# Writing the first tile's outputs straight to their rows of x, with padded values, in an attention and two-MLP kernel

**Profile.** The page is one execution under the profiler, slowest core; times in us unless marked ns, Lnnn a source line. Parts: engine busy times, 40 slices in busy tenths (PEclk is TensorE's granted clock), DMA queues, the critical chain, the costliest instruction groups (busy, mean ns, idle before and its releaser), DMA issues.

```text
span 942.6 us, 14046 instructions
## 1 busy us (share of the span) xinstructions
PE 906.0 (96%) x5102; PEld 738.5 (78%) x5102; DVE 868.4 (92%) x1017; ACT 673.0 (71%) x848; POOL 148.0 (16%) x134
## 2 busy tenths in 40 slices
PE   8587999999999999999999999999999999999997
PEld 6465778887788878888878878888888888888886
DVE  8559999999999999999889999999999999999996
ACT  5469987888768888887898898565655555655553
POOL 1123322222222222223232221000000000000000
PEclk9888999999999999999999999999999999999999
DMA  9956542233222223230204394010010010000000
GB/s 265 266 150 169 115 95 65 71 75 77 77 56 55 88 56 87 70 87 18 84 25 143 101 204 82 34 67 1 1 67 1 1 68 0 34 1 1 34 1 33
DMA packets 43204, 68.94 MB, mean 73 GB/s; under 512 B 4864, under 2 KB 26368, under 8 KB 43136
## 3 DMA queue, kind: packets, MB, share of 16 engines
q1 hardware_dynamic: 38672, 56.97, 21.1%
q0 software_dynamic: 3888, 10.62, 6.6%
q10 hardware_dynamic: 576, 0.46, 0.2%
HBM read 49.16 MB, written 9.44 MB: 62 GB/s over the span
## 4 chain that ended last, share of the span: by engine, by line
PE 61%; DVE 18%; issue 6%; ACT 5%; SPq 4%; DMA 3%; POOL 1%; DVEq 0%; ACTq 0%; POOLq 0%
PE PS L426 10%; PE PS L428 10%; PE PS L427 10%; PE PS L446 9%; PE PS L448 9%; PE PS L447 9%; DVE T L854 3%; SPq L246 3%; DVE T L864 3%; DVE GL L869 2%; DVE T L818 2%; DMA LD<-akq 2%; DVE T L846 2%; DVE SM L788 1%; POOL T L207 1%
## 5 line engine op out<-in xcount | busy, mean ns | idle before, releaser
L426 PE MATMUL PS<-X,WH 128*128 128x512 f32 x576 | 230.1, 400 | 19.8 <-DMA X<-GL 14.3
L428 PE MATMUL PS<-X,WL 128*128 128x512 f32 x576 | 225.8, 392 | 0.0
L427 PE MATMUL PS<-X,WH 128*128 128x512 f32 x576 | 225.7, 392 | 0.0
L446 PE MATMUL PS<-GH,WH 128*128 128x512 f32 x570 | 222.8, 391 | 2.5 <-DVE GL L869 1.6
L447 PE MATMUL PS<-GL,WH 128*128 128x512 f32 x570 | 222.2, 390 | 0.0
L448 PE MATMUL PS<-GH,WL 128*128 128x512 f32 x570 | 222.0, 389 | 0.0
L600 ACT ACTIVATE GH<-T 128x1024 fp32r<-128x1024 f32 x96 | 101.5, 1057 | 135.3 <-DVE T L864 135.0
L207 POOL TENSOR_TENSOR T<-T 128x512 f32<-128x512 f32 x96 | 123.6, 1291 | 363.2 <-DVE T L854 129.7
L426 PEld LDWEIGHTS PS<-X,WH 128*128 128x128 f32 x576 | 108.9, 189 | 45.3 <-issue 19.5
L446 PEld LDWEIGHTS PS<-GH,WH 128*128 128x128 f32 x570 | 107.3, 188 | 26.7 <-DVE GL L869 3.0
L428 PEld LDWEIGHTS PS<-X,WL 128*128 128x128 f32 x576 | 108.9, 189 | 23.4
(11 more groups left out here) (79 smaller groups left out, 1022.1 us busy)
## 6 DMA issues: line engine op xcount, KB each, us to landing
RAW<-w SPq DMA_DIRECT2D x27, 384.0 KB, 7.0
WL<-w POOLq DMA_DIRECT2D x27, 384.0 KB, 6.1
LD<-akq SPq DMA_DIRECT2D x20, 448.0 KB, 4.1
X<-XA SPq DMA_DIRECT2D x42, 144.0 KB, 2.7
x<-XO SPq DMA_DIRECT2D x6, 768.0 KB, 3.9
QK<-x SPq DMA_DIRECT2D x6, 768.0 KB, 4.4
LD<-akq SPq DMA_DIRECT2D x20, 224.0 KB, 4.6
V<-v SPq DMA_DIRECT2D x21, 192.0 KB, 4.5
```

The lines of the kernel that those rows point to most:

```text
L426: e.matmul(h, WH[:, f, wk], XH[:, b, k, :], start=k == 0, stop=False)
L427: e.matmul(h, WH[:, f, wk], XL[:, b, k, :], start=False, stop=False)
L428: last = e.matmul(h, WL[:, f, wk], XH[:, b, k, :], start=False, stop=k == KT - 1)
L446: e.matmul(bank[j], WH[:, f, wj], GH[:, b, :], start=start, stop=False)
```

**Old kernel.**

- time, median of 3 (lowest, highest): 946.83 us (946.49, 948.04)
- the profiled execution: time, span: 944.36 us, 942.6 us
- TensorE busy: 906.0 us (96%)
- VectorE busy: 868.4 us (92%)
- ScalarE busy: 673.0 us (71%)
- GpSimd busy: 148.0 us (16%)
- mean granted clock: 0.989

**Computes.**

```python
# attention: 4 batches, 8 heads, 768 tokens, head size 48
for t in range(S):
    state = alpha[:, :, t, :, None] * state + np.einsum('bhd,bhe->bhde', k[:, :, t], v[:, :, t])
    y[:, :, t] = np.einsum('bhd,bhde->bhe', q[:, :, t], state)
# x: 3072 tokens x 384; d_ff 2048
h = x @ w_in
g = (a[0] + a[1]*h + a[2]*h**2 + a[3]*h**3) / (1 + |b[0]|*|h| + |b[1]|*h**2 + 1e-6)
x2 = g @ w_out
h = x2 @ w_in2
out = (h * np.tanh(np.log1p(np.exp(h)))) @ w_out2
```

**Patch.** For the first tile (steps 0 to 3), the outputs of the heads of pair 3 are computed as slices of 16 rows placed behind the 48 rows of the six other heads, so that one bank holds 3 x 128 rows in the order of x. Values and carried state of pair 3 are padded with 16 zero columns in front of each slice (GpSimd makes VP, VectorE DP), a matmul of zeros opens the bank, and the high and low parts are written into X directly. Block 0 waits for `x_low` and not for layings. The order of rows, and with it the host's order of the input weights and the layings of later tiles (8 transfers where there were 6), is new. The queue's order of loads, the number of weights split before the blocks (6 for 7), and the place of block 0 in TensorE's program change too: it now stands ahead of the scores of step 4.

```diff
--- before.py
+++ after.py
@@ -33,9 +33,11 @@
 FREE = BLOCKS - FB
-AT_ONCE = 7
-LATER = {4: (9, 10, 11), 5: (12, 13, 14, 15)}
-SPLITS1 = {2: (7,), 3: (8,), 5: (9,), 7: (10, 11), 9: (12,), 11: (13, 14), 13: (15,)}
+AT_ONCE = 6
+LATER = {4: (11, 12, 13), 5: (14, 15)}
+Q = 16
+LAID = 8
+SPLITS1 = {2: (6,), 3: (7, 8), 5: (9,), 7: (10, 11), 9: (12,), 11: (13, 14), 13: (15,)}
 SPLITS2 = {86: (0,), 88: (1,), 90: (2,), 92: (3,), 94: (4, 5), 96: (6, 7), 98: (8, 9), 100: (10, 11), 102: (12, 13),
...
@@ -150,22 +153,19 @@
         Y4 = Y.rearrange("p (a n) -> p a n", a=PAIRS)
-        def outputs(c):
-            if 0 < c < SPT:
-                return (GH, GH, GL)[c - 1][:, (0, 2, 0)[c - 1]:(2, 4, 2)[c - 1], :].rearrange(
-                    "p a (j s n) -> p (a j) s n", j=2, s=2)
-            return XA[:, :, :, :]
+        Y3 = Y4[:, 0:KT, :]
+        spare = 3 * (EARLY - 1) * TILE + (EARLY - VB) * D_MODEL
+        VP = T[:, spare:spare + SPT * 4 * KT * Q].rearrange("p (c i k n) -> p c i k n", c=SPT, i=2, k=KT)
+        DP = T[:, spare + SPT * 4 * KT * Q:spare + (2 * SPT + 1) * 2 * KT * Q].rearrange("p (k n) -> p k n", k=KT)
+        ZEROS = GL[0:2 * Q, GB - 1, 0:KT * STEP]
 
...
             b, t = (c // SPT) % 2, slice((c % SPT) * STEP, (c % SPT + 1) * STEP)
-            xa = outputs(c)
             for i, p in HALVES:
-                yield X[i * DH:(i + 1) * DH, b, :, :, t], xa[p:p + DH, 0:KT, :, :]
-                yield X[2 * DH:P, b, i, :, t], xa[p:p + 32, KT, :, :]
-                yield X[2 * DH + 16 * i:2 * DH + 16 * (i + 1), b, 2, :, t], xa[p + 32:p + DH, KT, :, :]
+                yield X[p:p + DH, b, :, :, t], XA[p:p + DH, 0:KT, :, :]
+                for k in range(KT):
+                    yield X[p + DH:p + ODD, b, k, :, t], XA[p + k * Q:p + (k + 1) * Q, KT, :, :]
 
@@ -182,6 +182,16 @@
             e.memset(CA[:, 5:6], 2.0).then_inc(S["consts"], 1)
+
+            e.memset(ZEROS[:, :].bitcast(F32), 0.0).then_inc(S["zeros"], 1)
+            e.memset(DP[:, :, :], 0.0).then_inc(S["state_zeros"], 1)
+            e.memset(VP[:, :, :, :, :], 0.0).then_inc(S["pad_zeros"], 1)
+            e.wait_ge(S["pad_zeros"], 1)
+            for c in range(SPT):
+                e.wait_ge(*values_arrived(c))
+                e.tensor_copy(VP[:, c, :, :, Q:2 * Q],
+                              values(c)[:, KT * 2 * DH:D_MODEL].rearrange("p (i k n) -> p i k n", i=2, k=KT)).then_inc(
+                                  S["v_padded"], 1)
 
@@ -242,7 +252,7 @@
                 e.wait_ge(S["x_low"], c + 1)
-                for to, of in itertools.islice(x_place(c), 3 if c == SPT - 1 else 6):
+                for to, of in x_place(c):
                     e.dma_start(to.bitcast(F32), of.bitcast(F32)).then_inc(S["x_laid"], 16)
@@ -274,15 +284,11 @@
             load_kq(5)
-            lay_x(0)
             load_w(0, 6)
-            lay_x(1)
-            load_w(0, 7)
-            lay_x(2)
-            lay_x(3)
+            load_v(5)
+            for f in range(7, 11):
+                load_w(0, f)
             load_alpha(6)
-            load_v(5)
-            load_w(0, 8)
             for c in range(SPT, STEPS):
@@ -383,13 +389,53 @@
 
+            def clear_y():
+                e.matmul(Y[:, 0:KT * STEP], ZEROS[:, 0:P], ZEROS[:, :], start=True, stop=False)
+
+            def y_begin_at_rows(c):
+                if not carries(c):
+                    return
+                e.wait_ge(S["decayed_state"], carried(c))
+                e.wait_ge(S["state_padded"], carried(c))
+                e.wait_ge(S["decayed_q"], c + 1)
+                e.wait_ge(S["x_low"], c)
+                clear_y()
+                for k in range(KT):
+                    for i, p in HALVES:
+                        e.matmul(Y3[p:p + DH, k, :], DC[p:p + DH, k, :], QK[p:p + DH, c % 2, k, :],
+                                 start=False, stop=False)
+                for k in range(KT):
+                    for i, p in HALVES:
+                        m = e.matmul(Y3[p + 2 * Q:p + 4 * Q, k, :], DP[p:p + DH, k, :], QK[p:p + DH, c % 2, KT, :],
+                                     start=False, stop=False)
+                m.then_inc(S["y_begun"], 1)
+
+            def y_end_at_rows(c):
+                e.wait_ge(S["masked0"], c + 1)
+                e.wait_ge(S["masked1"], c + 1)
+                e.wait_ge(*values_arrived(c))
+                e.wait_ge(S["v_padded"], c + 1)
+                if carries(c):
+                    e.wait_ge(S["y_begun"], carried(c))
+                else:
+                    clear_y()
+                for k in range(KT):
+                    for i, p in HALVES:
+                        e.matmul(Y3[p + 2 * Q:p + 4 * Q, k, :], VP[:, c, i, k, :], SM[:, i, KT, :],
+                                 start=False, stop=False)
+                for k in range(KT):
+                    for i, p in HALVES:
+                        m = e.matmul(Y3[p:p + DH, k, :], values(c)[:, (2 * k + i) * DH:(2 * k + i + 1) * DH],
+                                     SM[:, i, k, :], start=False, stop=k == KT - 1)
+                m.then_inc(S["y_made"], 1)
+
             def y_end(c):
...
                     e.wait_ge(S["y_begun"], carried(c))
-                elif c:
+                else:
                     e.wait_ge(S["x_low"], c)
@@ -402,7 +448,10 @@
                     e.wait_ge(s_wl[f], 16)
-                    e.wait_ge(S["x_laid"], 96 * (i + 1) * SPT)
+                    if i:
+                        e.wait_ge(S["x_laid"], 16 * LAID * SPT * i)
+                    else:
+                        e.wait_ge(S["x_low"], SPT)
                     if n >= FREE + 5:
@@ -455,20 +504,22 @@
             keep_warm(6)
-            for c in range(SPT + 1):
+            e.wait_ge(S["zeros"], 1)
+            for c in range(SPT):
                 scores(c)
-                y_begin(c)
+                y_begin_at_rows(c)
+                keep_warm((4, 0, 0, 0)[c])
                 if c == SPT - 1:
-                    y_end(c)
+                    y_end_at_rows(c)
                     new_state(c)
-                elif c < SPT:
+                else:
                     new_state(c)
-                    y_end(c)
-                if c < SPT:
-                    transpose_k(c + 1)
-                    keep_warm((4, 3, 3, 10)[c])
-            keep_warm(4)
+                    y_end_at_rows(c)
+                transpose_k(c + 1)
+                keep_warm((5, 3, 3, 1)[c])
             block_in(0)
+            scores(SPT)
+            y_begin(SPT)
             block_in(1)
@@ -539,14 +590,18 @@
 
+            def x_high_at_rows(c):
+                e.wait_ge(S["y_made"], c + 1)
+                e.activation(XH[:, 0, :, c * STEP:(c + 1) * STEP], Y3, ACT.Copy).then_inc(S["x_high"], 1)
+
             def x_high(c):
...
                 e.wait_ge(S["y_made"], c + 1)
-                if c >= SPT:
-                    e.wait_ge(S["x_laid"], 96 * c)
+                if c > SPT:
+                    e.wait_ge(S["x_laid"], 16 * LAID * (c - SPT))
                 if i >= 2:
                     e.wait_ge(S["hidden"], (i - 1) * FB)
-                e.activation(outputs(c)[0:ROWS, :, 0, :], Y4[0:ROWS, :, :], ACT.Copy).then_inc(S["x_high"], 1)
+                e.activation(XA[0:ROWS, :, 0, :], Y4[0:ROWS, :, :], ACT.Copy).then_inc(S["x_high"], 1)
 
@@ -625,44 +680,39 @@
             inverse_decay(1)
-            x_high(0)
+            x_high_at_rows(0)
             copy_kt(1)
...
             w_high(0, 1)
-            x_high(1)
+            x_high_at_rows(1)
             copy_kt(2)
...
             w_neg(0, 2)
-            x_high(2)
+            x_high_at_rows(2)
             copy_kt(3)
...
             w_high(0, 4)
-            x_high(3)
+            x_high_at_rows(3)
             copy_kt(4)
-            e.wait_ge(S["x_low"], SPT)
-            for to, of in itertools.islice(x_place(SPT - 1), 3, 6):
-                e.dma_start(to.bitcast(F32), of.bitcast(F32)).then_inc(S["x_laid"], 16)
             w_neg(0, 4)
             w_high(0, 5)
-            inverse_decay(5)
-            w_neg(0, 5)
             e.wait_ge(S["coef"], 16)
             e.activation(CA[:, 6:8], CF[:, 4:6], ACT.Abs).then_inc(S["abs_b"], 1)
-            for f in range(6, AT_ONCE):
-                w_high(0, f)
-                w_neg(0, f)
+
             def split(n):
...
             rational(0)
+            inverse_decay(5)
+            w_neg(0, 5)
             rational(1)
@@ -802,9 +852,23 @@
 
+            def pad_state(c):
+                if not carries(c):
+                    return
+                e.wait_ge(S["state_zeros"], 1)
+                e.tensor_tensor(
+                    DP[0:ROWS, :, Q:2 * Q], G1[0:ROWS, KT * DH:PAIRS * DH].rearrange("p (k n) -> p k n", k=KT),
+                    DEC[0:ROWS, c % 2, KT:PAIRS, STEP:STEP + 1].to_broadcast([ROWS, KT, Q]),
+                    ALU.mult).then_inc(S["state_padded"], 1)
+
+            def x_low_at_rows(c):
+                t = slice(c * STEP, (c + 1) * STEP)
```

(15 more changed lines are left out.)

**Forecast.** The prediction took the kernel to be bound by transfers where the change acts. The first cubic's lead of 7.7 us off 946.8 us gave about 939 us; it predicted 938.5 us, range 931 to 943.5.

**After the run.** The edit saved 1.3% of the run time.

The kernel after the change takes 933.68 us (median of 4 runs, 933.45 to 934.05) and the kernel before 946.66 us (median of 4, 945.96 to 948.04). The ratio is 0.9865, with a 95% interval from 0.9849 to 0.9881: 13.0 us less. In a later measurement, beside one of the experiments, the two took 933.89 and 945.93 us (ratio 0.9880, 0.9847 to 0.9912): 12.0 us less. The profiled execution after took 933.46 us, with a span of 931.7 us against 942.6 us before.

What follows compares the result with a forecast made beforehand.

Steps and rivals of the forecast that it cites:

- Block 0's start: First tile: attention outputs split and ready near 32 to 34 us, so TensorE could start 17 to 19 us earlier.
- Not all of it reaches the end, since VectorE waits for an alpha load: Before VectorE's first cubic: the scan of step 6, released by its alpha load, comes first and limits TensorE's 17 to 19 us.
- When the alpha load lands: Load queue before step 6's scan: 0.6 MB less, 3 to 4 us; scan near 48 us, first cubic near 49.5 us.
- The lead is carried to the end: After the first cubic: VectorE and ScalarE carry the first tile, the lead neither made up nor lost; later tiles only shift.
- A warmer start of TensorE, which gives about as much back: First tile's blocks: a warmer TensorE start offsets one more weight split on ScalarE, partly hidden; no separate size given.
- The other side, about 950 us: Start: longer TensorE chain and GpSimd's waits for v delay corrections, blocks stall, alpha lands later; about 950 us; slower: chance 0.05.
- The other outcome named, about 14 us if the transfers keep up and the attention steps set the pace,: Start of the kernel: if transfers keep up, attention steps set the pace and the gain is about 14 us; no chance given.
- the 7.7 us of the sum: Whole kernel: the first cubic's 7.7 us lead taken off 946.8 us, giving about 939 us.

**Why the prediction was right in direction and short by a third.**

The main cause of the measured 13.0 us is that the laying transfers of the first tile (24 of them, 1.57 MB, 21 of them in the queue of the loads) no longer stand in that queue ahead of the load of alpha for step 6. VectorE scans that alpha ahead of the first cubic, its first instruction on the hidden values. SyncE issues the load at 36.81 us in place of 43.51 us and the scan starts at 44.69 us in place of 51.70 us: 7.0 of the 10.6 us by which the first cubic comes earlier. The other 3.6 us are mostly a wait of 4.09 us for ScalarE that the cubic had behind the scan, because block 0, the first block of matmuls on x, had started only at 51.13 us. With 24 like transfers put back ahead of the load, and block 0 free of them, the kernel took 943.42 us beside 945.87 us for the kernel before; without them it took 933.9 us. These copies held the load until 46.80 us, longer than the layings had, so the 9.5 us between the two times are the price of the copies, and the layings' own share may be less.

- **Block 0's start.** The prediction had the first tile ready near 32 to 34 us, also with the longer chain of matmuls, and TensorE free to start 17 to 19 us earlier. The low parts end at 34.57 us and block 0 starts at 34.92 us in place of 51.13 us, 16.2 us earlier: slightly too optimistic, as the last low part had ended at 31.29 us before, 3.3 us earlier. With the clearing, the padding and the padded matmuls left out, the first low part of the hidden values came 2.7 us earlier.
- **Not all of it reaches the end, since VectorE waits for an alpha load.** This held: the scan of step 6 waited 1.94 us for its load in the kernel after, and 10.29 us with the copies put back ahead of it.
- **When the alpha load lands, the step that failed.** The prediction reckoned it by bytes: the queue keeps 0.6 MB less, 2.4 us at 250 GB/s, rounded up to 3 to 4 us for the short rows, for which no row gave a price. That put the scan near 48 us and the first cubic near 49.5 us, 7.7 us earlier. The scan started at 44.69 us, 7.0 us earlier, and the cubic at 46.58 us, 10.6 us earlier. What moved was the time of issue, by 6.7 us: before, the load's turn came only when SyncE had issued the layings (43.51 us); after, it is issued when the scan of step 5 is done (36.81 us). The first of the four layings also did not belong in the stretch from 32.76 us: it was issued from 14.82 to 28.31 us. And the four weight loads, three of them counted against the alpha load, had been issued from 21.03 to 25.88 us, long before it. Moved behind it, they brought the scan to 42.56 us but the kernel no gain that shows (934.15 us).
- **Each such transfer keeps SyncE for about 0.6 us.** That is what the sum in bytes lacked. With the 24 copies placed behind the alpha load of step 6, issuing them took 16.93 us, at a median of 0.61 us each, and the alpha load of step 7 waited for its turn until 55.08 us. They slow the transfers too: with the copies ahead of the load the transfer engines moved 238 GB/s with a busy share of 1.10 from 32.0 to 44.7 us, without them 285 GB/s with 1.04. Whether their rows of 512 bytes or their way within the chip's memory does that, no run isolates.
- **The lead is carried to the end.** The lead was 11.6 us at the first hidden low part, 9.7 us after a later scan waited 1.84 us for its alpha load, and 10.9 us at the end of the spans. So it was roughly kept. The medians differ by 2 us more, as the profiled run of the kernel before was shorter than most (944.36 us against a median of 946.66 us).
- **A warmer start of TensorE, which gives about as much back.** The start was warmer. In the kernel before, most of the first matmuls of block 0 took 0.63 us each, at a granted clock of 0.50, the 1.2 GHz level, behind 14.30 us in which TensorE had been idle. After, they took 0.39 to 0.48 us at 1.00, the 2.4 GHz level. But TensorE pays for it later: it then waited 2.68 us for VectorE, and from 61.2 to 68.0 us its clock was 0.55 and its matmuls took 0.63 us again, where the kernel before had 1.00 from 60 to 70 us. What the two come to in time, no run isolates:

```profile
51.10:53.80 2.70, 2.67 (x6) 2.14 (x7) 1.37 (x4) 0.00 (x0) 0.00 (x0) 0.50 0.74 168
60.00:70.00 10.00, 9.84 (x79) 7.69 (x78) 9.62 (x15) 9.80 (x15) 2.32 (x3) 1.00 0.26 46
...
61.20:68.00 6.80, 6.73 (x27) 5.11 (x28) 6.65 (x8) 6.70 (x11) 2.26 (x3) 0.55 0.92 174
```

The first two rows are of the kernel before, the last of the kernel after; the clock is the third number from the end.

- **The other side, about 950 us.** It had GpSimd's waits for v and the longer chain delay the weights' corrections until the blocks stall. Block 0 did not wait for its weights.
- **The other outcome named, about 14 us if the transfers keep up and the attention steps set the pace,** is nearer to the 13.0 us than the 7.7 us of the sum. But the first cubic is not set by the chain of the attention steps alone: the chain (until 42.75 us), the alpha load (44.69 us) and two products of GpSimd that slow the scan (until about 45.4 us) end close together, which is why taking one of them away, by moving the load, gave nothing that shows.

**What to carry to other kernels.**

When transfers are taken out of a queue, look for the load behind them that an engine waits for, and for the time at which it is issued: the gain is how much earlier that load lands, and many transfers delay its issue by their number (here about 0.6 us each), which a sum of bytes over bandwidth misses. Count against such a load what is issued shortly ahead of it, not all that stands ahead of it in the program. Moving the same transfers to another place does not remove their cost if the next step's load stands behind them; here a wait of 10.29 us came back one step later as one of 9.87 us. Before you shorten the wait that ends last, ask what would end next.

**What the runs showed of the hardware.**

**VectorE's scan is slowed by GpSimd's products.** Four scans of 112x128 take 1.37 us together when GpSimd is idle. With two GpSimd products beside them they took 3.48 us. Two parts of the scan, seen alone (the duration follows the start), in the kernel with the alpha load moved forward:

```profile
42.90 1.46 DVE L800 TENSOR_TENSOR_SCAN DEC<-LD,ONES 112x128 f32<-112x128 f32 x1
...
44.28 1.44 DVE L800 TENSOR_TENSOR_SCAN DEC<-LD,ONES 112x128 f32<-112x128 f32 x1
```

Each lasts a little longer than a product (1.29 us) and not the usual 0.4 us. The Trainium skill, page "SBUF — State Buffer", section "SBUF: two separate sides", states that VectorE with two SBUF inputs and GpSimd reading SBUF exclude each other for a whole instruction; by that rule the trace agrees, with two scans of 1.44 and 1.46 us beside two products.

**A queue can be occupied while the transfer engines are not full.** Issuing 24 transfers of 16 to 144 KB with 512-byte rows took SyncE 16.93 us, from 37.01 us on, and the load behind them was issued only at 54.03 us. The DMA share was 1.10 until 44.7 us, then 0.82 until 51.7 us. One such issue took at least 0.595 us, 0.609 us at the median; the 160 layings of the kernel after, spread from 49.4 to 452.9 us, had a median of 0.597 us, 27 of its loads of weights, of 384 KB each, one of 0.429 us. What in these transfers makes their issue longer, no run isolates.
